# First batch of a fused attention and MLP kernel: two load queues, head pairs pipelined, spatial weights turned between v-half products

**Profile.** How to read it: one execution, slowest core, us unless ns; L and a number is a source line. 1 busy time by engine, 2 the same in 40 slices (tenths; PEclk the granted TensorE clock), 3 DMA queues, 4 the chain that set the end, 5 groups by cost and what they waited for, 6 DMA issues and landing times.

```text
span 1503.5 us, 20076 instructions
## 1 busy us (share of the span) xinstructions
PE 1444.1 (96%) x7865; PEld 1259.6 (84%) x7865; DVE 656.9 (44%) x1095; ACT 503.2 (33%) x873; POOL 386.6 (26%) x306
## 2 busy tenths in 40 slices
PE   3699999999999999999999999999999999999997
PEld 2599999989898989897888888888888888888886
DVE  3696868777777778574321111212111121111111
ACT  3555555455555555544211111111111111111111
POOL 3463544636364636333000001010010101001010
PEclk9999999999999999999999999999999999999999
DMA  7403132222323131145000000000000000000001
GB/s 191 108 10 83 47 79 59 62 74 52 84 52 84 44 92 44 36 143 173 1 28 14 15 29 28 29 28 28 1 28 28 28 28 28 28 0 28 0 28 28
DMA packets 134314, 74.06 MB, mean 49 GB/s; under 512 B 103104, under 2 KB 119616, under 8 KB 133248
## 3 DMA queue, kind: packets, MB, share of 16 engines
q1 hardware_dynamic: 134272, 73.47, 17.2%
HBM read 54.57 MB, written 18.87 MB: 49 GB/s over the span
## 4 chain that ended last, share of the span: by engine, by line
PE 74%; DVE 15%; ACT 4%; POOL 4%; issue 3%; SPq 0%; DMA 0%; DVEq 0%; ACTq 0%; POOLq 0%
PE psum L774 9%; PE psum L776 9%; PE psum L775 9%; PE psum L864 9%; PE psum L866 9%; PE psum L865 9%; PE psum L619 7%; PE psum L594 2%; POOL us L1261 2%; PE psum L563 1%; DVE vn_full L1457 1%; DVE stats L1446 1%; DVE tmp_u L1464 1%; PE psum L566 1%; DVE tmp_v L1430 1%
## 5 line engine op out<-in xcount | busy, mean ns | idle before, releaser
L1585 DVE SCALAR_TENSOR_TENSOR hid_lo<-psum,hid_hi 128x512 fp32r<-128x512 f32 x144 | 99.6, 692 | 617.8 <-ACT hid_hi L1075 617.8
L1075 ACT ACTIVATE hid_hi<-psum 128x512 fp32r<-128x512 f32 x144 | 86.1, 598 | 577.2 <-PE psum L776 577.2
L774 PE MATMUL psum<-ub_hi,slab_hi 128*128 128x512 f32 x576 | 227.3, 395 | 0.0
L1342 POOL TENSOR_TENSOR oT<-ub_lo,ub_hi 128x512 f32<-128x512 f32 x36 | 46.2, 1317 | 703.4 <-PE psum L879 700.9
L864 PE MATMUL psum<-hid_hi,slab_hi 128*128 128x512 f32 x576 | 224.2, 389 | 1.1 <-ACT tmp_u L915 1.1
L776 PE MATMUL psum<-ub_hi,slab_lo 128*128 128x512 f32 x576 | 224.5, 390 | 0.0
L866 PE MATMUL psum<-hid_hi,slab_lo 128*128 128x512 f32 x576 | 224.2, 389 | 0.0
L775 PE MATMUL psum<-ub_lo,slab_hi 128*128 128x512 f32 x576 | 224.2, 389 | 0.0
L865 PE MATMUL psum<-hid_lo,slab_hi 128*128 128x512 f32 x576 | 224.1, 389 | 0.0
L864 PEld LDWEIGHTS psum<-hid_hi,slab_hi 128*128 128x128 f32 x576 | 108.1, 188 | 23.8 <-issue 1.3
L776 PEld LDWEIGHTS psum<-ub_hi,slab_lo 128*128 128x128 f32 x576 | 108.1, 188 | 22.9
(11 more groups left out here) (149 smaller groups left out, 2800.3 us busy)
## 6 DMA issues: line engine op xcount, KB each, us to landing
ub_full<-u_scratch SPq DMA_DIRECT2D x9, 1024.0 KB, 5.5
k_full<-in_k SPq DMA_DIRECT2D x64, 128.0 KB, 2.7
v_full<-in_v SPq DMA_DIRECT2D x32, 256.0 KB, 2.8
q_full<-in_q SPq DMA_DIRECT2D x64, 128.0 KB, 2.7
u_scratch<-us SPq DMA_DIRECT2D x32, 256.0 KB, 2.0
slab_full<-in_moe_w_ch SPq DMA_DIRECT2D x32, 256.0 KB, 5.8
out_dram<-obuf SPq DMA_DIRECT2D x8, 1024.0 KB, 3.9
k_full<-in_k SPq DMA_DIRECT2D x64, 32.0 KB, 2.3
```

Of the source, the lines that this page charges most:

```text
L774: mm(o, slab_hi[m][:, 0, wc], ub_hi[s][:, kk], start=(kk == 0), stop=False)
L1075: nc.scalar.activation(hid_hi[:, m % 2], psum[:, 4 + m % 2, :], ACT.Relu).then_inc(hh_ready.sem, 1)
L1585: ve.scalar_tensor_tensor(out=hid_lo[:, m % 2], in0=psum[:, 4 + m % 2, :], scalar=0.0, in1=hid_hi[:, m % 2].bitcast(F32), op0=ALU.max, op1 ...
```

**Starting point.**

- median of 3 runs: 1506.76 us (1505.52 to 1506.83)
- profiled execution: 1505.37 us, span 1503.5 us
- granted TensorE clock, mean of the span: 0.996
- PE busy: 1444.1 us (96%)
- DVE busy: 656.9 us (44%)
- ACT busy: 503.2 us (33%)
- POOL busy: 386.6 us (26%)
- chain that ended last: PE 74%, DVE 15%, ACT 4%, POOL 4%, issue 3%

**Reference program.**

```python
# q, k, v: (8, 8, 576, 64)
q_s = softmax(q, axis=-1);  k_s = softmax(k, axis=2)          # both with 1e-9 added to the sum
kv = einsum('bhsd,bhse->bhde', k_s, v)
x = einsum('bhsd,bhde->bhse', q_s, kv)                        # heads joined: (8, 576, 512)
h = gelu_tanh(x @ w_in)                                       # w_in 512 x 1024
u, v = h[..., :512], h[..., 512:]
v_n = (v - mean(v)) / sqrt(var(v) + 1e-6) * g_ln
v_s = einsum('ts,bsd->btd', w_sg, v_n) + b_sg                 # w_sg 576 x 576
x = x + (u * v_s) @ w_out
u = x + (x^T @ U @ V)^T                                       # U 576 x 32, V 32 x 576
out = u + max(u @ w_ch1, 0) @ w_ch2                           # w_ch1 512 x 2048
```

**Modification.** Only the prologue of batch 0 and the one-time weight work change. ScalarE issues the loads of k of pair 1 and q of pairs 0 and 1; SyncE issues the rest in a new order, with the w_sg loads after the v half of w_in. All engines take the head pairs in an interleaved order, so that x of a pair follows its kv and qT; x of batch 0 waits for its own pair alone, and kv of pair 2 has a PSUM bank of its own. On GpSimd v_lo of pairs 0 and 1 comes ahead of k_lo. The turning of w_sg stands between the v-half products of batch 0, in other PSUM slots; ScalarE copies each turned piece twice (once in float32 to wsg_full, once rounded to wsg_hi) and GpSimd subtracts. VectorE's part of the w_in split goes to GpSimd. The splits of w_out, U and V and the scaling of b_sg and g_ln move into batch 0, the scaling to ScalarE; the functions that load k, v and q take the queue as an argument.

```diff
-QT_SLOT_0 = (2, 0, 1, 2)
-WSG_SLOT = (2, 0, 1, 2, 0)
+QT_SLOT_0 = (0, 1, 1, 2)
+X_SLOT_0 = (2, 0, 0, 1)
+WSG_SLOT = (1, 3, 1, 3, 1)
...
+            bank = 6 if is_early(b, p) and p == 2 else 7
+            return psum[:, bank, (p % 2) * 256:(p % 2) * 256 + P + 2]
...
-            for p in range(PAIRS):
-                load_k(0, p)
-            for p in (0, 1):
-                load_v(0, p)
+            load_k(nc.sync, 0, 0)
+            load_v(nc.sync, 0, 0)
+            load_v(nc.sync, 0, 1)
+            load_k(nc.sync, 0, 2)
+            load_k(nc.sync, 0, 3)
+            load_v(nc.sync, 0, 2)
+            load_q(nc.sync, 0, 2)
+            load_v(nc.sync, 0, 3)
+            load_q(nc.sync, 0, 3)
+            win_d = w_in.rearrange("(k p) n -> p k n", p=P)
+            nc.sync.dma_start(win_full[:, :, G:2 * G], win_d[:, :, G:2 * G]).then_inc(ld_w["win_v"], 16)
             for c0, src in ((0, w_sg), (S, w_sg[:, SM:S])):
                 n = src.shape[1]
                 nc.sync.dma_start(wsg_raw[:, 0:4, c0:c0 + n], src[0:SM, :].rearrange("(p j) s -> p j s", j=4)
                                   ).then_inc(ld_w["wsg"], 16)
                 nc.sync.dma_start(wsg_raw[0:SR, 4, c0:c0 + n], src[SM:S, :]).then_inc(ld_w["wsg"], 16)
-            for p in (0, 1):
-                load_q(0, p)
-            for p in (2, 3):
-                load_v(0, p)
-            win_d = w_in.rearrange("(k p) n -> p k n", p=P)
-            nc.sync.dma_start(win_full[:, :, G:2 * G], win_d[:, :, G:2 * G]).then_inc(ld_w["win_v"], 16)
-            for p in (2, 3):
-                load_q(0, p)
             nc.sync.dma_start(win_full[:, :, 0:G], win_d[:, :, 0:G]).then_inc(ld_w["win_u"], 16)
...
+                if is_early(b, p) and p == 2:
+                    pe.wait_ge(ksub_ready.sem, ksub_ready.done(b, 3))
+                elif is_early(b, p):
+                    pe.wait_ge(kvl_ready.sem, kvl_ready.done(b, p - 2))
...
+            def x(b, m, free=None):
+
+                if isinstance(b, int) and b == 0:
+                    pe.wait_ge(qTl_ready.sem, qTl_ready.done(b, m))
+                    pe.wait_ge(kvl_ready.sem, kvl_ready.done(b, m))
...
+                    if j == 0 and kk != 1:
+                        pe.wait_ge(xl_ready.sem, xl_ready.done(b, max(kk, 1)))
...
+                    if m == 0 and first:
+                        pe.wait_ge(lo_wsg, j + 1)
...
-                if js >= 3:
-                    pe.wait_ge(lo_wsg, js - 2)
+                if js >= 2:
+                    pe.wait_ge(full_wsg, js - 1)
...
-            for g in range(2):
-                kmax_T(0, g)
-                kmax_B(0, g)
+            kmax_T(0, 0)
+            kmax_B(0, 0)
             kv(0, 0, first=True)
-            kv(0, 1, first=True)
+            kmax_T(0, 1)
+            qT(0, 0)
+            kmax_B(0, 1)
+            qT(0, 1)
+            kv(0, 1)
+            x(0, 0)
+            kv(0, 2)
+            qT(0, 2, (qTl_ready.sem, qTl_ready.done(0, 1)))
+            x(0, 1)
+            kv(0, 3)
+            qT(0, 3, (xl_ready.sem, xl_ready.done(0, 0)))
+            x(0, 2, (xl_ready.sem, xl_ready.done(0, 1)))
+            x(0, 3)
+            pe.wait_ge(s_lo["win_v"], 1)
+            v_half(0, 0)
             turn_wsg(0)
+            v_half(0, 1)
             turn_wsg(1)
+            v_half(0, 2, (vg_ready.sem, vg_ready.done(0, 0)))
             turn_wsg(2)
-            kv(0, 2, first=True)
             turn_wsg(3)
-            kv(0, 3, first=True)
+            v_half(0, 3)
             turn_wsg(4)
-            qT(0, 0, (lo_wsg, 4))
-            qT(0, 1, (lo_wsg, 5))
-            qT(0, 2)
-            qT(0, 3, (qTl_ready.sem, qTl_ready.done(0, 0)))
-            for m in range(KT):
-                x(0, m)
-            pe.wait_ge(s_lo["win_v"], 2)
-            for j in range(TT):
-                v_half(0, j, (vg_ready.sem, vg_ready.done(0, 0)) if j == 2 else None)
+            v_half(0, 4, (full_wsg, 4))
             pe.wait_ge(s_lo["win_u"], 1)
+            pe.wait_ge(full_wsg, TT)
...
+            load_k(nc.scalar, 0, 1)
+            load_q(nc.scalar, 0, 0)
+            load_q(nc.scalar, 0, 1)
             act.wait_ge(s_const, 4)
             copy(identr[:, :], ident[:, :]).then_inc(s_identr, 1)
+
             def wsg_h(js):
                 act.wait_ge(pe_wsg, js + 1)
+                copy(wsg_full[:, js, 0:SM], feat_bank(WSG_SLOT[js], 0))
+                copy(wsg_full[:, js, SM:S], feat_bank(WSG_SLOT[js], 1)[:, 0:SR])
                 copy(wsg_hi[:, js, 0:SM], feat_bank(WSG_SLOT[js], 0))
-                copy(wsg_hi[:, js, SM:S], feat_bank(WSG_SLOT[js], 1)[:, 0:SR]).then_inc(hi_wsg, 1)
-
+                copy(wsg_hi[:, js, SM:S], feat_bank(WSG_SLOT[js], 1)[:, 0:SR]).then_inc(full_wsg, 1)
+
+            v_hi_(0, 0)
+            v_4(0, 0)
+            v_hi_(0, 1)
             k_exp(0, 0)
+            q_exp(0, 0)
             k_exp(0, 1)
-            v_hi_(0, 0)
-            v_hi_(0, 1)
+            v_4(0, 1)
+            q_exp(0, 1)
+            v_hi_(0, 2)
+            qT_h(0, 0)
+            kv_h(0, 0)
+            v_4(0, 2)
+            v_hi_(0, 3)
+            qT_h(0, 1)
             k_exp(0, 2)
+            q_exp(0, 2)
             k_exp(0, 3)
-            v_4(0, 0)
-            v_4(0, 1)
-            q_exp(0, 0)
-            v_hi_(0, 2)
-            kv_h(0, 0)
-            wsg_h(0)
-            q_exp(0, 1)
             kv_h(0, 1)
-            v_hi_(0, 3)
-            wsg_h(1)
-            v_4(0, 2)
-            wsg_h(2)
-            v_4(0, 3)
+            x_h(0, 0)
             act.wait_ge(ld_w["win_v"], 16)
             copy(win_hi[:, :, G:2 * G], win_full[:, :, G:2 * G]).then_inc(s_hi["win_v"], 1)
+            q_exp(0, 3)
+            qT_h(0, 2)
+            v_4(0, 3)
+            x_h(0, 1)
             kv_h(0, 2)
-            wsg_h(3)
-            wsg_h(4)
             kv_h(0, 3)
-            q_exp(0, 2)
-            q_exp(0, 3)
-            qT_h(0, 0)
-            qT_h(0, 1)
+            qT_h(0, 3)
+            x_h(0, 2)
+            x_h(0, 3)
             act.wait_ge(ld_w["win_u"], 16)
             copy(win_hi[:, :, 0:G], win_full[:, :, 0:G]).then_inc(s_hi["win_u"], 1)
-            qT_h(0, 2)
-            qT_h(0, 3)
-            for m in range(KT):
-                x_h(0, m)
+            for j in range(TT):
+                gelu_v(0, j)
+                if j >= 2:
+                    vn_h(0, j - 2)
+                tanh_v(0, j)
+                wsg_h(j)
+            act.wait_ge(ld_w["wout"], 16)
+            copy(wout_hi[:, :, :], wout_full[:, :, :]).then_inc(s_hi["wout"], 1)
 
             def small_weights():
+                act.wait_ge(ld_w["b"], 16)
+                nc.scalar.activation(bias_h[:, 0:SM].rearrange("q (j p) -> q j p", j=4),
+                                     b_raw[:, 0:SM].rearrange("q (p j) -> q j p", j=4), ACT.Copy, scale=0.5)
+                nc.scalar.activation(bias_h[:, SM:S], b_raw[:, SM:S], ACT.Copy, scale=0.5)
+                act.wait_ge(ld_w["g"], 16)
+                nc.scalar.activation(gh[:, :], gamma[:, :], ACT.Copy, scale=0.5).then_inc(s_bias, 1)
                 act.wait_ge(s_zero, 1)
                 act.wait_ge(ld_w["u"], 32)
                 for c in (0, 2, 3):
@@ -1052,16 +1096,6 @@
                 copy(v4[:, 0:SM].rearrange("r (j p) -> r j p", j=4), v_raw[:, 0:SM].rearrange("r (p j) -> r j p", j=4))
                 copy(v4[:, SM:S], v_raw[:, SM:S]).then_inc(s_hi["v"], 1)
 
-            small_weights()
-            act.wait_ge(ld_w["wout"], 16)
-            copy(wout_hi[:, :, :], wout_full[:, :, :]).then_inc(s_hi["wout"], 1)
-            for j in range(TT):
-                gelu_v(0, j)
-                if j >= 2:
-                    vn_h(0, j - 2)
-                tanh_v(0, j)
-            act.wait_ge(s_lo["v"], 1)
...
             def batch(b, first=False, last=False):
...
+                if first:
+                    small_weights()
...
+            def wsg_l(js):
+                pool.wait_ge(full_wsg, js + 1)
+                sub(wsg_lo[:, js], wsg_full[:, js], wsg_hi[:, js]).then_inc(lo_wsg, 1)
+
+            v_lo_(0, 0)
+            q_sub(0, 0)
+            v_lo_(0, 1)
             k_lo_(0, 0)
+            q_sub(0, 1)
             k_lo_(0, 1)
-            v_lo_(0, 0)
-            v_lo_(0, 1)
-            k_lo_(0, 2)
-            k_lo_(0, 3)
-            q_sub(0, 0)
-            q_sub(0, 1)
+            q_mul(0, 0)
             v_lo_(0, 2)
-            v_lo_(0, 3)
-            q_mul(0, 0)
             q_mul(0, 1)
             q_sub(0, 2)
+            k_lo_(0, 2)
             q_sub(0, 3)
+            v_lo_(0, 3)
             q_mul(0, 2)
+            k_lo_(0, 3)
+            pool.wait_ge(s_hi["win_v"], 1)
+            sub(win_lo[:, 0:2, G:2 * G], win_full[:, 0:2, G:2 * G], win_hi[:, 0:2, G:2 * G])
             q_mul(0, 3)
-            pool.wait_ge(s_hi["win_v"], 1)
-            sub(win_lo[:, 0:2, G:2 * G], win_full[:, 0:2, G:2 * G], win_hi[:, 0:2, G:2 * G]).then_inc(s_lo["win_v"], 1)
```

(173 more changed lines are left out.)

**Effect.** Change in run time: -0.97%.

The changed kernel takes 1491.86 us (median of 4 runs, 1489.40 to 1492.97) against 1506.14 us of the kernel before on the same chip: ratio 0.9903, 95% interval 0.9890 to 0.9915, so 14.3 us less. The profiled execution has a span of 1490.8 us, 12.7 us less than the 1503.5 us of before.

The account below looks back on a forecast made before the run. Latency and order were taken to bound the prologue, and TensorE what follows. A 24 us earlier v-half start less 6.9 and 2 us given back, about 15 us net, gave 1492 us, 8 in 10 between 1484 and 1500.

Parts of the forecast that it names:

- No engine is full in the prologue: Before batch 0's v-half products: in the first 70 us TensorE is busy 35.01 and VectorE 37.20 us, so latency and order bound.
- a gain of 24 us: Start of batch 0's v-half products: about 46 us in place of 70.19.
- VectorE's remaining 32 us of work: Prologue: VectorE's other work, 37.20 less 4.83 us, must be done before the v-half products can start.
- 9 us of hand-offs: Prologue: estimated time for hand-offs between engines before the v-half products start.
- a second queue that lands the first k pair some 2 us sooner: Start of the prologue: a second engine issues the first k and q loads; first k pair some 2 us sooner.
- the wave: Prologue: kv, qT and x products of a head pair run together instead of stage by stage; no size of its own.
- the w_in split off VectorE: Prologue: VectorE's split of half of w_in, 4.83 us, leaves the way to xT_lo.
- The turned spatial weights no longer stand in the way of the prologue: Prologue: the turned spatial weights no longer stand between kv and qT; no size of its own.
- five turns of 1.37 us: Between batch 0's v-half products, on TensorE, which is full there: 6.9 us given back.
- 2 us for evictions and the w_out split: ScalarE's doubled evictions of turned weights and GpSimd's w_out split inside batch 0: an estimated 2 us more given back.
- its way to slower: Prologue: serial wave waits on fixed engine orders, v halves at about 63 us, v stage stalled 12 us: 1511 us; slower 0.04.
- Later batches are unchanged: After batch 0: later batches stay TensorE-bound, so the net shift of about 15 us reaches the end.

**Why the prediction was right.**

The main cause of the 14.3 us is the interleaved order of the head pairs in batch 0. With that order alone undone on all four engines the kernel took 1511.81 us, which is 19.3 us more than the changed kernel and 5.0 us more than before, and the first v-half product moved from 42.71 to 62.65 us.

- **No engine is full in the prologue, so order and latency bound it.** Right. The kernel before had 35.01, 37.20, 29.62 and 29.27 us of work on TensorE, VectorE, ScalarE and GpSimd in its first 70 us; the changed one gets 46.47, 45.13, 40.50 and 41.97 us done in them.
- **The v-half products start at about 46 us, a gain of 24 us: VectorE's remaining 32 us of work, 5 us before the first k lands, 9 us of hand-offs.** They start at 42.71 us, a gain of 27.5, so the sum was 3.5 us short. The mis-sized term is the 32 us. Up to the start VectorE has 28.58 us of work and is idle for 14.1 us, 5.0 of them before the first k lands, which leaves 9.1 us of idle time for the hand-offs. The prediction took only the split of w_in off VectorE; the change also takes the subtractions of w_sg (4.10 us in the kernel before) and the scaling of b_sg and g_ln (0.87 us) off it; 27.4 us would have been left. That the other two terms fit is not a proof that VectorE bounds the start. It stands on the chain of waits up to there for only 2.7 us; GpSimd stands on it for 12.1 us without a gap, from 11.44 us on, and for 3.9 us more from 29.00 us on, and TensorE for most of what follows.
- **Three sources of that gain: a second queue that lands the first k pair some 2 us sooner, the wave, the w_in split off VectorE.** The wave carries it. The first k did not come sooner: VectorE's first maximum over k begins at 6.33 us, in the kernel before at 5.15. What the second queue brings sooner is q and the k behind the first. With all loads on one queue again the kernel took 6.1 us more than the changed one; with k_lo put ahead of v_lo on GpSimd again about 3.4 us more, which the prediction had not priced. Both are worth something inside the wave and do not add to the 19.3 us; for k_lo the intervals of the two times overlap. VectorE's split of w_in was never undone alone. The kernel with the old order, two queues and the split wholly on GpSimd starts its v halves at 62.65 us; the kernel before without the turning of w_sg, with one queue and the split shared, at 63.34 us. So outside the wave queue and split together bring 0.7 us of start, or about 2.8 us if one adds the 2.1 us by which the 24 matmuls of x were slower in the first of the two at a lower clock; the split showed 4.83 us on VectorE.
- **The turned spatial weights no longer stand in the way of the prologue.** True, but worth 6.5 us only: the kernel before without any turning took 1500.30 us.
- **Given back: five turns of 1.37 us, 6.9 us, plus 2 us for evictions and the w_out split.** This is the term that was too small: 8.9 us against some 13.2 (27.5 - 14.3). The turning in its new place costs 11.6 us (the changed kernel without it took 1480.96 us), and it is made differently. A turn of five matmuls is 0.80 us by its row there, less than the 1.37 us taken for it. The larger part is 2.70 and 3.43 us in which TensorE waits for ScalarE to evict the fourth and the fifth turned piece from banks that the next product needs. A turned piece is evicted only behind the square and the tanh of the v half before it. The prediction had the evictions at part of 2 us and did not ask where in ScalarE's fixed order they stand; only its way to slower, with v halves at 63 us and a stalled v stage, did. With the old order of the pairs and the rest of the change that way came true: v halves from 62.65 us, and 1511.81 us in all.
- **Later batches are unchanged, so the shift reaches the end.** Right to about 1 us behind the first batch: the lead is 11.8 us at TensorE's first matmul of the first product with w_out, 12.7 us at the last addition of the batches and 12.7 us in the span. Within batch 0 it falls from 18.6 us, at the first u half, to that 11.8. Most of this is TensorE's clock, which the prediction left out: 24 matmuls that take 3.2 us at the higher level (2.4 GHz) took 6.06 us at the start of the u half, behind the wait for the fifth turned piece, and 5.58 us at 95.65 us; together 5.2 us. From 90 to 105 us the granted clock is 1.00 in the kernel before and 0.77 in the changed one. The rest is TensorE's wait of 1.79 us for k_lo. Its chain goes back over 3.1 us of scaling and copying of b_sg, g_ln, U and V on ScalarE, which the change has put ahead of the exponential of k. Moving this and the w_out split ahead of batch 0 changed nothing measurable (1492.95 us), but in that kernel TensorE waited 2.82 us for another operand behind the split of w_out, so what this work costs stays open.

The sum was 24 - 6.9 - 2 = 15 us and the measured one is 14.3 us: the gain was put too low by 3.5 us and the give-back too low by some 4.3 us, and the two errors cancelled. That order and not work bounds the prologue was right; that the number came within 1 us was luck.

**What to carry to other kernels.**

Where no engine is full, sum each engine's work in the stretch and look at what stands between the first and the last stage: letting each unit of work run through all stages, in one order agreed on all engines, was worth more here (19.3 us) than the largest piece of work left out (11.6 us). When such a sum is made, take off an engine everything that the change takes off it. Work moved out of such a stretch has to be priced where it lands: on the full engine, and in the buffers that the landing place frees only through a third engine's program order. Write the eviction of a buffer that the next product needs ahead of work that itself waits, and test a move by leaving the moved work out at both places. The difference of the two prices is what the move is worth if nothing else differs between the two kernels; here the order did too, and one more kernel, with the work back in its old place, would have settled it.

**What the runs showed of the hardware.**

TensorE's clock has two levels, 1.2 and 2.4 GHz, and a rearranged order moves the stretches at the lower one. The windows of the kernel before and then of the changed kernel:

```profile
90.00:105.00 15.00, 15.00 (x115) 15.00 (x115) 14.31 (x23) 10.65 (x18) 11.44 (x11) 1.00 0.00 1
```

```profile
90.00:105.00 15.00, 13.21 (x81) 13.00 (x80) 8.07 (x15) 5.83 (x13) 13.51 (x10) 0.77 0.20 48
```

The same 15 us hold 115 matmuls in one and 81 in the other. Ahead of the drop TensorE of the changed kernel had waited 1.79 us for k_lo and then run the short matmuls of kv, while in the kernel before it had no gap there. From 95 to 100 us the granted clock was 0.50.

The subtraction of 1024 elements for w_in took 4.83 us on VectorE in the kernel before, from 60.16 to 64.99 us, while GpSimd ran its own of 2048 elements from 59.35 to 63.91 us; behind GpSimd's end only 1.08 us are left for it. The two on GpSimd, which the earlier trace rows has in one row, the second by itself:

```profile
59.35 4.56 POOL L1219 TENSOR_TENSOR win_lo<-win_full,win_hi 128x2048 fp32r<-128x2048 f32 x1
```

The Trainium skill, "SBUF — State Buffer", section "Who interferes with whom", says that a VectorE instruction with two operands in SBUF contends with a GpSimd instruction that reads SBUF, over a shared read interface that is locked exclusively, so that the one issued later is held up. The trace agrees: VectorE's instruction, begun 0.81 us behind GpSimd's, ended 1.08 us behind its end. In spite of it, taking the split from VectorE was not shown to shorten the kernel by itself.
